# The last output tile of a fused attention and two-FFN kernel: its store moved from GpSimd's queue to SP's

### What is the reference?

```python
def reference(q, k, v, moe_*, moe2_*):          # q, k, v: (8, 8, 576, 64) float32
    x = attention_in_chunks_of_64(q, k, v)      # softmax(q k^T / 8) v within each chunk
    x = heads_side_by_side(x)                   # (4608, 512)
    h = np.maximum(x @ w_in, 0.0)               # (4608, 2048)
    x = h * h @ w_out                           # (4608, 512)
    g, val = x @ w_gate, x @ w_val              # (4608, 1536) each
    return g * (1.0 / (1.0 + np.exp(-g))) * val @ moe2_w_out   # (4608, 512)
```

### Which lines change?

GpSimd no longer stores the last tile (`PAIRS - 1`, second), and its last wait is for the eight tiles before. SP's program, behind its last weight load, waits for each of the four copies of the last tile and issues one store of 128 rows (256 KB) for it, counted on a new semaphore, and waits until all four have landed.

```diff
-        out_stored = sem("out_stored")
+        out_stored, last_stored = sem("out_stored"), sem("last_stored")
...
             with sp.Fori(0, PAIRS) as p:
                 serve_pair(p)
+
+            for s in range(SUBS):
+                sp.wait_ge(o_dve if s % 2 else o_act, 2 * (TILES - 1) + s // 2 + 3)
+                sp.dma_start(out_tile[PAIRS - 1, 1][P * s:P * s + P], y_out[:, s, :]).then_inc(last_stored, 16)
+            sp.wait_ge(last_stored, 16 * SUBS)
...
-                for second in range(2):
+                for second in range(2 if more else 1):
                     store_tile(GROUPS2(p, second), (p, second))
...
-            pool.wait_ge(out_stored, OUTS * TILES)
+            pool.wait_ge(out_stored, OUTS * (TILES - 1))
```

### What did one profiled run look like?

One profiled execution on the slowest core, in us unless ns is written; L12 is line 12 of the kernel. 1 busy time (PEld: TensorE's weight loads), 2 busy tenths in 40 slices (PEclk: granted clock), 3 DMA queues, 4 the chain that ended last, 5 costly groups with the idle time before them and its releaser, 6 DMA issues.

```text
span 1747.6 us, 27309 instructions
## 1 busy us (share of the span) xinstructions
PE 1692.1 (97%) x9576; PEld 1377.9 (79%) x9576; DVE 986.3 (56%) x1514; ACT 430.7 (25%) x696; POOL 479.1 (27%) x718
## 2 busy tenths in 40 slices
PE   5899999999999999999999999999999999999997
PEld 4678888888888888888888888877887788778875
DVE  4774756666575746574434355564556555555551
ACT  1222222222222222222232121232113211322121
POOL 5977677777677100000500100011000100000001
PEclk8899999999999999999999999999999999999999
DMA  7534434343444312112424565516553555435521
GB/s 166 149 86 116 118 108 113 97 130 99 122 104 117 62 44 42 48 34 78 139 73 123 148 204 146 157 42 216 146 156 86 186 146 151 121 98 158 144 71 38
DMA packets 267564, 200.14 MB, mean 115 GB/s; under 512 B 202656, under 2 KB 202656, under 8 KB 265376
## 3 DMA queue, kind: packets, MB, share of 16 engines
q1 hardware_dynamic: 248672, 132.18, 29.9%
q0 software_dynamic: 17600, 57.69, 10.2%
q10 hardware_dynamic: 1152, 8.39, 1.1%
HBM read 155.19 MB, written 42.99 MB: 113 GB/s over the span
## 4 chain that ended last, share of the span: by engine, by line
PE 92%; DVE 3%; SPq 1%; issue 1%; DMA 0%; ACT 0%; POOL 0%; DVEq 0%; ACTq 0%
PE acc L472 39%; PE hb L472 36%; PE ab L472 15%; SPq L286 1%; PE ab L514 1%; PE ab L490 1%; DVE tmp L933 1%; DMA kn<-in_k 0%; DVE tmp L911 0%; DVE hid L936 0%; POOL out L451 0%; PE acc L501 0%; DVE total L907 0%; DVE y_out L1024 0%; DVE hid L1042 0%
## 5 line engine op out<-in xcount | busy, mean ns | idle before, releaser
L472 PE MATMUL hb<-x,w 128*128 128x512 f32 x1728 | 420.1, 391 | 5.7 <-DVE kt L885 4.4
L472 PE MATMUL acc<-hid,w 128*128 128x512 f32 x1728 | 425.0, 395 | 0.3 <-DVE hid L936 0.3
L472 PEld LDWEIGHTS hb<-x,w 128*128 128x128 f32 x1728 | 324.3, 188 | 75.4 <-DVE kt L885 5.2
L472 PEld LDWEIGHTS acc<-hid,w 128*128 128x128 f32 x1728 | 320.4, 188 | 69.7 <-issue 0.7
L472 PE MATMUL acc<-w,hid 128*128 128x512 f32 x1296 | 304.8, 390 | 5.4 <-DVE y_out L1024 3.5
L472 PEld LDWEIGHTS acc<-w,hid 128*128 128x128 f32 x1296 | 242.6, 188 | 58.8 <-ACT y_out L801 5.1
L933 DVE TENSOR_TENSOR tmp<-tmp 128x512 f32<-128x512 f32 x144 | 117.9, 819 | 286.1 <-ACT tmp L735 266.5
L451 POOL DMA_DIRECT2D out<-y_out x72 | 38.0, 530 | 829.2 <-ACT y_out L801 826.0
L472 PE MATMUL hb<-xc,w_slot 128*128 128x512 f32 x1008 | 248.6, 392 | 9.0 <-DVE gated L1053 5.6
L472 PE MATMUL ab<-xc,w_slot 128*128 128x512 f32 x1008 | 246.3, 389 | 0.0
L472 PEld LDWEIGHTS hb<-xc,w_slot 128*128 128x128 f32 x1008 | 189.1, 188 | 52.1 <-DVE gated L1053 7.2
(11 more groups left out here) (102 smaller groups left out, 1389.9 us busy)
## 6 DMA issues: line engine op xcount, KB each, us to landing
w_slot<-sums SPq DMA_DIRECT2D x384, 256.0 KB, 2.8
sums<-cut_out POOLq DMA_DIRECT2D x96, 256.0 KB, 3.0
vn<-in_v SPq DMA_DIRECT2D x144, 64.0 KB, 2.4
out<-y_out POOLq DMA_DIRECT2D x72, 128.0 KB, 2.7
qn<-in_q SPq DMA_DIRECT2D x128, 64.0 KB
kn<-in_k SPq DMA_DIRECT2D x128, 64.0 KB
mid<-y_raw ACTq DMA_DIRECT2D x8, 1024.0 KB, 3.9
b_raw<-mid POOLq DMA_DIRECT2D x4, 2048.0 KB, 11.9
```

Of the source, the lines that this page charges most:

```text
L472: mm = nc.tensor.matmul(dst, stat[a], mov[b], start=first and i == 0, stop=last and i == 2, skip_group_check=more)
```

### How fast was the old version?

| | |
|---|---|
| time, median of 3 runs | 1745.89 us (1745.54 to 1748.8) |
| the profiled execution's own time | 1749.58 us |
| its span | 1747.6 us |
| PE busy | 1692.1 us, 97% |
| DVE, POOL, ACT busy | 986.3, 479.1, 430.7 us |
| chain that ended last | PE 92%, DVE 3%, SP's queue 1% |
| stores of `out` | 72, 128 KB each, from GpSimd, 38.0 us of issuing |

### Did it help?

New time over old: 0.9946, so faster.

| | before | after |
|---|---|---|
| time, median (5 runs each) | 1746.47 us (1745.54 to 1749.42) | 1737.65 us (1737.39 to 1739.55) |
| ratio to before, 95% interval | 1 | 0.9946 [0.9933, 0.9959] |
| span of the profiled execution | 1747.6 us | 1735.7 us |
| PE busy | 1692.1 us | 1692.7 us |
| end of the last copy to `y_out` | 1736.06 us | 1733.28 us |

The last row has nearly all of it: behind the last copy 9.1 us are gone. The 2.8 us by which the two last copies stand apart lie within the scatter of the executions: in the six kernels profiled here this copy ends between 1732.19 and 1738.28 us, though all run the same matmuls, and single runs of the kernel before lie between 1744.62 and 1752.29 us.

What follows compares the result with a forecast made beforehand. The chain of last matmul, copy to y_out, issue and landing of the last stores, and closing was taken to bound the end. 1745.9 - 1.4 = 1744.5 us, predicted as 1744.4 us, 8 times in 10 between 1742.0 and 1746.4 us.

Steps and rivals of the forecast that it cites:

- TensorE does not set the end; a chain of last copy, issue, landing and closing does.: At the kernel's end, last matmul, copy to y_out, issue and landing of last stores, and closing set the time, not TensorE.
- The issue leaves the chain and the last landing comes 1.4 us earlier.: Last tile's stores: SP issues the fourth about 1736.1 us, landing at 1738.9 against 1740.5; 1.6 us less, 1.4 taken off.
- Some 7 us follow the landing.: Behind the last landing, near 1740.5 us, the span ends only at 1747.6 us, some 7 us later.
- far case: Behind the landing, part of the 7 us is GpSimd's own queue and passes early; 3 us would give 1741.5 us.

### Why was the forecast wrong?

The main cause of the gain is an instruction that the forecast never priced. When GpSimd ends its part of the program, its sequencer, which takes the engine's instructions in turn, runs one that the trace names DRAIN: 6.43 us in the kernel before, starting only once its last stores had landed at 1740.7 us, with every other engine done. In the changed kernel GpSimd is done after the tile before the last; its DRAIN takes 5.78 us from 1704.4 us on, hidden under matmuls, and SP, now last, drains in 7 ns. Between the last landing and the end of the span there were 6.9 us and now there are 0.4: 6.5 of the 9.1 us that went behind the last copy.

- *TensorE does not set the end; a chain of last copy, issue, landing and closing does.* Right. TensorE's busy time stayed (1692.1 and 1692.7 us), and 9.1 us went behind the last copy, against a measured gain of 9.4 us [7.2 to 11.7].
- *The issue leaves the chain and the last landing comes 1.4 us earlier.* Right in kind, too small. From the end of the last copy to the landing it was 4.6 us and became 2.0: a gain of 2.6 us. The last issue begins at once instead of 1.8 us later. The forecast let the last store of before land 2.6 us after its issue, the median of its eight, and the last new one 2.8 us, the median of loads of the same size; they took 2.8 and 2.0 us.
- *Some 7 us follow the landing.* Seen, and then left standing as a constant. This is the step that failed: the sum carried the 7 us over unchanged (1745.9 - 1.4 = 1744.5 us, put down as 1744.4), and named only as a far case that 3 us of it might belong to GpSimd's queue and pass early. In truth 6.5 us of it went. The trace of before would have told it: the view of the sequencers' last instructions names the 6.43 us DRAIN and its engine.
- *The late wait, not the transfers, makes the DRAIN cost.* Shown: with the changed kernel's stores left on SP and GpSimd only made to wait for their landing, the DRAIN was again 5778 ns, now at the very end, and the gain fell from 9.4 us [7.2 to 11.7] to 3.7 us [1.9 to 5.2]. With all eight stores left on GpSimd and its last wait given to SP, the DRAIN ran beside the landing, ended 4.0 us after it instead of 6.6, and 3.0 us [1.4 to 4.5] were gained.
- *Queue or number of stores?* Mostly the queue. Eight stores of 64 rows from SP gained 7.2 us [4.9 to 9.4]; four stores of 128 rows from GpSimd 1.6 us [-0.3 to 3.3], by the trace 2.0 us. The larger stores are still worth some 2.7 us on SP, since an issue of 64 rows kept it 597 ns and one of 128 rows 336 ns.

The Trainium skill, "VectorE: DVE Perf Modes", section "The DRAIN you can't avoid", describes the DRAINs of the preamble and postamble as about 12 ns, constant, on all five engines. SP's closing DRAIN comes near that (7 ns). GpSimd's does not (5778 to 6432 ns), nor do those of TensorE, VectorE and ScalarE (4028, 730 and 626 ns in the kernel before, each ending within 0.1 us of its engine's last work). The trace puts them all under a line of the kernel's own program, so it is not shown that they are the ones the page means; for this kernel the measurement decides.

What stays open is what the DRAIN does. Its length rose by 82 ns for each output store that GpSimd issued, from 64 to 72 of them; carried down to none, which no run shows, that line would leave 0.5 us (5778 less 64 times 82). GpSimd issued 284 transfers in the whole kernel before, 212 of them loads and stores ahead of or between the output stores. At 82 ns each, all 284 would make 23 us, so these 212 do not count at that price; why not is open. SP issued 858 transfers in the changed kernel and its DRAIN took 7 ns.

### What carries over to other kernels?

Subtract the end of the chain of waits from the span; if microseconds are left, look at the sequencers' last instructions before calling them fixed. An engine that closes slowly should end its part early: here GpSimd's last work was given to SP, whose closing cost 7 ns. The last store should be issued right behind the last copy, in as few transfers as the copies allow: here four large stores from SP closed the kernel 2.7 us sooner behind the last copy than eight small ones.

### What did the runs show of the hardware?

- GpSimd's closing DRAIN took 5778, 6105 and 6432 ns after 64, 68 and 72 output stores, when it began after their landing. It was the same 5778 ns just after its own stores had landed and some 30 us later. Begun before the landing, while stores were still being issued, it was recorded as 7517 ns and ended 6.4 us after the last issue, without waiting for the landing.
- On SP's queue a store of 64 rows of 2 KB took 597 ns to issue and one of 128 rows 336 ns: the smaller was the slower. On GpSimd's queue the two took 527 and 545 ns.
- Four stores of 256 KB close together landed 2.0 us after their issue from SP and 2.5 us from GpSimd.
